# A new order of operand preparation in a fused attention and feed-forward kernel, with the softmax scale on VectorE

**Profiler page.** The page is one execution under the profiler, slowest core; times in us unless marked ns, Lnnn a source line. Parts: engine busy times, 40 slices in busy tenths (PEclk is TensorE's granted clock), DMA queues, the critical chain, the costliest instruction groups (busy, mean ns, idle before and its releaser), DMA issues.

```text
span 1527.4 us, 19235 instructions
## 1 busy us (share of the span) xinstructions
PE 1451.1 (95%) x7440; PEld 1200.6 (79%) x7440; DVE 798.3 (52%) x1102; ACT 434.3 (28%) x711; POOL 368.9 (24%) x306
## 2 busy tenths in 40 slices
PE   7979889989989989999999999999989999999998
PEld 5757667868868788888887888888978888888887
DVE  6665565565464553244323545454487555555550
ACT  4633332332331122343332222221212222222221
POOL 5672452352442210013454110101330000000000
PEclk9989899999999999999999999999989999999999
DMA  7634463544543465555434353433654333333430
GB/s 263 237 122 138 152 219 134 178 160 173 179 145 138 165 220 154 178 173 173 138 122 168 111 166 110 166 110 138 205 175 158 104 117 124 125 124 124 128 107 28
DMA packets 96412, 230.92 MB, mean 151 GB/s; under 512 B 9920, under 2 KB 16064, under 8 KB 92608
## 3 DMA queue, kind: packets, MB, share of 16 engines
q1 hardware_dynamic: 88688, 208.71, 40.4%
q10 hardware_dynamic: 7632, 20.97, 3.5%
HBM read 144.71 MB, written 84.93 MB: 150 GB/s over the span
## 4 chain that ended last, share of the span: by engine, by line
PE 78%; DVE 4%; DMA 3%; issue 1%; ACT 1%; SPq 1%; POOL 0%; ACTq 0%; DVEq 0%
PE bank L757 25%; PE bank L758 25%; PE bank L761 25%; PE bank L792 1%; PE bank L772 1%; DVE xop L1306 1%; DMA ab_dram<-ga_w 1%; DMA g_half<-gt 1%; DMA w3o_raw<-w3o_dram 1%; DMA g_dram<-gt 1%; DVE g_raw L1542 0%; PE bank L782 0%; DVE neg L1539 0%; DVE wab_ring L1306 0%; POOL wop L731 0%
## 5 line engine op out<-in xcount | busy, mean ns | idle before, releaser
L1496 DVE TENSOR_TENSOR gt<-bank,gt 128x512 f32<-128x512 f32 (+1 forms) x200 | 125.5, 636 | 199.8 <-PE bank L761 177.7
L757 PE MATMUL bank<-wo,g_hl 128*128 128x512 f32 x576 | 224.9, 390 | 1.8 <-DVE g_hl L1306 1.8
L758 PE MATMUL bank<-wo,g_hl 128*128 128x512 f32 x576 | 224.8, 390 | 0.0
L761 PE MATMUL bank<-wo,g_hl 128*128 128x512 f32 x576 | 224.6, 390 | 0.0
L757 PE MATMUL bank<-yop,wop 128*128 128x512 f32 x448 | 175.0, 391 | 1.9 <-ACT gt L1233 1.9
L761 PE MATMUL bank<-yop,wop 128*128 128x512 f32 x448 | 175.0, 391 | 0.0
L758 PE MATMUL bank<-yop,wop 128*128 128x512 f32 x448 | 175.0, 391 | 0.0
L1306 DVE TENSOR_TENSOR g_hl<-g_raw,g_hl 128x1024 fp32r<-128x1024 f32 x72 | 90.2, 1253 | 135.6 <-ACT g_hl L1248 135.6
L1248 ACT CAST g_hl<-g_raw 128x1024 fp32r<-128x1024 f32 x72 | 75.5, 1049 | 276.7 <-PE bank L761 245.7
L757 PEld LDWEIGHTS bank<-wo,g_hl 128*128 128x128 f32 x576 | 108.5, 188 | 24.6 <-issue 2.2
L761 PEld LDWEIGHTS bank<-wo,g_hl 128*128 128x128 f32 x576 | 108.5, 188 | 22.8
(11 more groups left out here) (152 smaller groups left out, 2604.9 us busy)
## 6 DMA issues: line engine op xcount, KB each, us to landing
g_dram<-gt SPq DMA_DIRECT2D x128, 256.0 KB, 2.4
g_raw<-g_dram SPq DMA_DIRECT2D x64, 512.0 KB, 4.1
wab_ring<-wab_dram SPq DMA_DIRECT2D x16, 1792.0 KB, 7.8
qk<-qkv SPq DMA_DIRECT2D x36, 512.0 KB, 5.4
ab_raw<-ab_dram SPq DMA_DIRECT2D x72, 256.0 KB, 2.8
vh<-qkv SPq DMA_DIRECT2D x36, 256.0 KB, 3.6
y_dram<-y_out ACTq DMA_DIRECT2D x9, 1024.0 KB, 4.1
yb<-y_dram SPq DMA_DIRECT2D x18, 512.0 KB, 6.8
```

The lines of the kernel that those rows point to most:

```text
L757: nc.tensor.matmul(dst, stat(HI), mov(HI), start=first, stop=False, skip_group_check=onto)
L758: nc.tensor.matmul(dst, stat(LO), mov(HI), start=False, stop=False, skip_group_check=onto)
L761: return nc.tensor.matmul(dst, stat(HI), mov(LO), start=False, stop=last, skip_group_check=onto)
L1496: return nc.vector.tensor_tensor(tile(n, i, dst), bank[BANKS_XYZ[i % 2][k]][:, 0:width(n)], tile(n, i, src), ALU.add)
```

**Starting point.**

| what | value |
|---|---|
| median of 3 runs | 1529.63 us (1524.59 to 1530.86) |
| the profiled execution's own time | 1529.21 us |
| its span | 1527.4 us |
| mean granted TensorE clock | 0.979 |
| PE busy | 1451.1 us (95%) |
| DVE busy | 798.3 us (52%) |
| ACT busy | 434.3 us (28%) |
| POOL busy | 368.9 us (24%) |
| PE's share of the chain that ended last | 78% |

**Task.**

```python
# attention over chunks of 64 keys: q, k, v are (8, 8, 576, 64)
scores = scale * np.matmul(q_c, k_c.transpose(0, 1, 2, 4, 3))      # scale = 1/8
scores = scores - np.max(scores, axis=-1, keepdims=True)
attn = np.exp(scores)
attn = attn / (np.sum(attn, axis=-1, keepdims=True) + 1e-09)
x = np.matmul(attn, v_c)           # laid out as (4608 tokens, 512)
# first feed-forward part: w1, w2 (512, 1024), w3 (1024, 1024), w_out (1024, 512)
a = x @ w1
b = x @ w2
x = (a * b @ w3) @ w_out
# second part: w_in (512, 2048), w_out (2048, 512), alpha (2048)
h = x @ w_in
g = np.maximum(h, 0.0) + alpha * np.minimum(h, 0.0)
out = g @ w_out
```

**Patch.** In the prologue and phase A: the softmax scale and the block sums T1 and T2 go from GpSimd to VectorE; splits and sums are placed differently around each block change; TensorE transposes the probabilities two products later, and issues the next step's product 1 before the attention product; the first two weight tiles are loaded into two buffers instead of one after the other; the splits of weight tiles 4 to 7 come earlier in a step; loads of w3o and of a*b are issued at other steps. In phase B: the loads of y for later blocks, of w_out and of the first four g tiles are issued from ScalarE's queue instead of SyncE's, w_out gets seven raw buffers instead of four, and the last stage's buffers trade places. The rest of the diff moves these functions and their waits with them.

```diff
--- before.py
+++ after.py
@@ -91,6 +91,10 @@
         b, i = divmod(c, 4)
         return b, (0, 2, 1, 3)[i] if b < LAST else (0, 2)[i]
+    def raw_set(f):
+        return f % 2 if f < 4 else 1
     def ring_use(f):
         return f // 2 % 2
@@ -148,11 +152,11 @@
         gt = [at(f"gt{i}", 184 + 8 * i, [4, TOK]) for i in range(2)]
-        wo_raw = [at(f"wo_raw{i}", op_at[i] + 4, [2, TOK]) for i in range(4)]
-        wo2_at = [8 * i if i < 5 else 144 + 8 * (i - 5) for i in range(STEPS)]
+        wo_raw = [at(f"wo_raw{i}", op_at[i] + 4, [2, TOK]) for i in range(OPS)]
+        wo2_at = [8 * i if i < 5 else 114 + 8 * (i - 5) for i in range(STEPS)]
         wo2 = [at(f"wo2_{i}", wo2_at[i], [2, 2, TOK], F32R) for i in range(STEPS)]
         g_raw = [at(f"g_raw{i}", 98 + 4 * i, [2, TOK]) for i in range(G_SLOTS)]
-        g_hl_at = [114 + 8 * i if i < 3 else 168 + 8 * (i - 3) for i in range(O_SLOTS)]
+        g_hl_at = [144 + 8 * i for i in range(O_SLOTS)]
         g_hl = [at(f"g_hl{i}", g_hl_at[i], [2, 2, TOK], F32R) for i in range(O_SLOTS)]
         neg = at("neg", 200, [2, TOK])
         o_sb = [at(f"o_sb{i}", 184 + 8 * i, [TS, TOK]) for i in range(2)]
@@ -463,6 +450,7 @@
             load_raw(2)
             load_wab(0)
             load_raw(3)
+            load_wab(1)
             sp.dma_start(alpha_sb[:, :], alpha).then_inc(alpha_loaded, 16)
             for s in range(2 * FA):
                 if s + RAW_SLOTS < 2 * FA:
@@ -472,11 +460,10 @@
 ...
                         load_v(c + 1)
-                if s in (4, 8, 12):
-                    load_wab(s // 4)
-                    if s == 8:
-                        store_wab(1)
+                if s in (6, 9):
+                    load_wab(s // 3)
             load_qk(5)
+            store_wab(1)
             store_wab(3)
             for s in range(A_STEPS):
@@ -498,17 +485,17 @@
                     store_wab(7)
                 if s % 2 == 0 and s >= 6 and s + 3 < A_STEPS:
                     load_ring(s + 3)
-                if s == FA * LAST + 1:
+                if s == FA * LAST:
                     for f in range(FA):
                         load_w3o(f)
-                if s == FA * LAST + 2:
+                if s == FA * LAST + 4:
                     for m in range(AB_RAW):
                         load_ab(m)
             store_ab(A_STEPS - 1)
             for m in range(AB_RAW, TILES):
                 load_ab(m)
                 if m == 4 * FA:
-                    load_y(0)
+                    load_y()
                 if m == 6 * FA:
                     load_w(0)
                     load_w(1)
@@ -641,43 +594,34 @@
                 nc.gpsimd.memset(probs_t[i][:, :, :, :], 0.0).then_inc(probs_t_zeroed, 1)
             pool.wait_ge(probs_t_zeroed, 2)
             build(0)
+            wab_sums(0)
+            wab_sums(1)
             for c in range(PROLOGUE_COUPLES):
-                wab_sums(c)
-                pool.wait_ge(wab_summed, 4 * c + 4)
+                wab_split_lo(c)
+                pool.wait_ge(wab_lo, c + 1)
                 build(c + 1)
-                wab_split_lo(c)
-            x_t1(0)
-            x_t2(0)
+                if c < 2:
+                    wab_sums(c + 2)
             x_t3(0)
             x_t4(0)
-            for i in range(2):
-                scale(2 * PROLOGUE_COUPLES + i)
             for s in range(A_STEPS):
                 n, f = divmod(s, FA)
-                if n < LAST and f == (7 if n < LAST - 1 else 3):
-                    x_t2(n + 1)
-                if softmax_in(s) is not None:
-                    for i in range(2):
-                        scale(2 * softmax_in(s) + i)
+                if n < LAST and f == FA - 1:
+                    x_t3(n + 1)
                 if scores_after(s) is not None:
                     if s == 0:
-                        pool.wait_ge(probs_ready, 2 * PROLOGUE_COUPLES + 2)
+                        pool.wait_ge(xt4_made, 1)
                     else:
                         pool.wait_ge(ab2_made, s)
                     if n and f == 0:
-                        pool.wait_ge(xt3_made, n + 1)
+                        pool.wait_ge(xt4_made, n + 1)
                     if s == 4:
                         pool.wait_ge(wab_summed, 28)
                     build(scores_after(s))
-                if n < LAST and f == (5 if n < LAST - 1 else 1):
-                    x_t1(n + 1)
-                if n and f == 0:
-                    x_t4(n)
                 ab2(s)
                 if n < LAST and f == FA - 1:
-                    x_t3(n + 1)
+                    x_t4(n + 1)
                 if s in (0, 2, 3, 4):
                     wab_sums({0: 4, 2: 5, 3: 6, 4: 7}[s])
@@ -851,17 +795,17 @@
                 a_product(0, j)
             for s in range(A_STEPS):
                 follows = s + 1 < A_STEPS
-                if attend_in(s) is not None:
-                    transpose_probs(attend_in(s))
                 a_product(s, 3)
                 if follows:
                     a_product(s + 1, 0)
+                if attend_in(s) is not None:
+                    transpose_probs(attend_in(s))
                 a_product(s, 4)
                 a_product(s, 5)
+                if follows:
+                    a_product(s + 1, 1)
                 if attend_in(s) is not None:
                     attend(attend_in(s))
-                if follows:
-                    a_product(s + 1, 1)
                 a_product(s, 6)
                 if follows:
                     a_product(s + 1, 2)
 ...
                     if c < PROLOGUE_COUPLES and s == TRANSPOSE_AT[c] // 4:
                         for i in range(2):
                             copy_probs(2 * c + i)
-                if s in (2, 6, 10, 13):
-                    wab_split_hi((2, 6, 10, 13).index(s))
+                if s in (2, 3, 8, 11):
+                    wab_split_hi((2, 3, 8, 11).index(s))
                 if s == FA:
                     for r in range(4):
                         keep_w3o(r)
@@ -1086,13 +1034,12 @@
                         store_w3o(r)
 ...
             x_hi(0, B21)
             for r in range(4, FA):
                 keep_w3o(r)
+            x_hi(0, B22)
             x_hi(0, T3)
-            x_hi(0, B22)
             x_hi(0, T4)
             for r in range(4, FA):
                 store_w3o(r)
@@ -1128,38 +1075,39 @@
             a_p1(0)
             for s in range(A_STEPS):
                 n, f = divmod(s, FA)
+                if n and f == 0:
+                    x_hi(n, T4)
                 if softmax_in(s) is not None:
                     exp(2 * softmax_in(s))
                     if s + 1 < A_STEPS:
                         a_p1(s + 1)
                     exp(2 * softmax_in(s) + 1)
                 else:
+                    if s + 1 < A_STEPS:
+                        a_p1(s + 1)
                     if attend_in(s) is not None:
                         for i in range(2):
                             copy_probs(2 * attend_in(s) + i)
-                    if s + 1 < A_STEPS:
-                        a_p1(s + 1)
-                if n and f == 0:
-                    x_hi(n, T4)
                 if n < LAST and f == FA - 2:
                     x_hi(n + 1, B11)
                 if attend_in(s) is not None:
                     for i in range(2):
                         keep_x(2 * attend_in(s) + i)
-                if n < LAST and f == FA - 1:
+                if n < LAST and f == FA - 2:
                     x_hi(n + 1, T2)
                     x_hi(n + 1, T1)
+                if n < LAST and f == FA - 1:
                     x_hi(n + 1, B21)
                     x_hi(n + 1, T3)
                     x_hi(n + 1, B22)
-                if s in (1, 2, 3, 5):
-                    wab_split_hi({1: 4, 2: 5, 3: 6, 5: 7}[s])
-                if n == LAST and 2 <= f < 6:
-                    w3o_hi(2 * f - 4)
-                    w3o_hi(2 * f - 3)
-                if n == LAST and f >= 6:
-                    ab_hi(2 * f - 12)
-                    ab_hi(2 * f - 11)
+                if s in (1, 2, 3, 4):
+                    wab_split_hi(s + 3)
+                if n == LAST and 3 <= f < 7:
+                    w3o_hi(2 * f - 6)
+                    w3o_hi(2 * f - 5)
+                if n == LAST and f == FA - 1:
+                    for m in range(4):
+                        ab_hi(m)
             def put_y(g):
 ...
+                act.wait_ge(yop_lo[T4], n)
+                act.wait_ge(t2_made, n)
+                if n == 1:
+                    act.wait_ge(wop_lo, STEPS)
+                act.wait_ge(y_stored[0], 16 * (n + 1))
+                act.dma_start(yb[0][:, :, :], y_dram[2 * n][:, 0:2, :]).then_inc(yb_loaded[0], 16)
+                if n < LAST:
+                    act.wait_ge(y_stored[1], 16 * (n + 1))
+                    act.dma_start(yb[1][:, :, :], y_dram[2 * n + 1][:, 0:2, :]).then_inc(yb_loaded[1], 16)
```

(145 more changed lines are left out.)

6 lines of the change are left out of this document (3 added, 3 removed).

**Forecast.** TensorE was taken to bound the kernel, busy for 1451.1 of 1527.4 us. Gains of 9, 4, 6, 3 and 2 us sum to 24 us, the added scale counted as nothing, giving 1506 us, range 1487 to 1528 us.

**After the run.** About level: a run takes 0.22% less time than it did.

The changed kernel takes 1524.55 us (median of 20 runs, 1521.24 to 1527.92), against 1527.48 us (1523.86 to 1532.32) for the kernel before, timed beside it. The ratio is 0.9978, with a 95% interval of 0.9969 to 0.9988: faster by 0.22%, some 3.4 us, where 24 us were forecast. The profiled execution has a span of 1526.1 us and a mean granted clock of 0.982.

A forecast was written before the change was run, and what follows sets the result against it.

The forecast's parts named there:

- within 0.5%: Whole kernel: the outcome that the time changes by no more than 0.5% either way; chance 0.13.
- TensorE's 76 us of idle time and its lowered clock: Whole kernel: the change can win only TensorE's 76 us of idle time and what a lowered clock costs.
- The clock's share: Loss to lowered clock: about 7 us at 80 to 110, 10 at 145 to 200, 5 at 1110 to 1140 us.
- Off the path I count it as nothing: Scale on VectorE: 28 times 0.7 to 0.8 us, 21 us of added work, counted as costing no time.
- I expect 9 of its 16 us back: Entry into phase A, 80 to 110 us: T1 and T2 made before the prologue ends win 9 us.
- The stretch of weight tiles 4 to 7: Phase A, 145 to 200 us: the one-buffer load chain stays, its splits come earlier; gain 4 us.
- A third of the waits at block changes: Block changes: twelve operand waits sum to 19.3 us; splitting T2 and T1 a step earlier wins 6 us.
- The waits for the scaled probabilities: PE's 6.1 us of these waits go with the later transpose; 3 us counted as not yet counted.
- The rival: Phase A: 2 us wait in each of 14 couples loses 28 us, giving 1534 us; slower by over 0.5%: 0.10.
- The second half of that rival: Phase A: VectorE makes its results later, part of the strongest way to a slower end.
- Phase B's end: End of phase B: a gain of 2 us.

**Why the prediction was wrong.**

The time of 1524.55 us lay inside the range of 1487 to 1528 us and on the side that was forecast, but the gain was some 3 us and not 24; "within 0.5%", which is what came, had a chance of 0.13. The main cause, shown by runs: two parts of the change cost about what the others win. The softmax scale on VectorE costs about 17 us in the changed kernel (with the scale alone put back on GpSimd it took 1507.4 us), and about 14 us when it is the only thing moved in the kernel before (1541.3 against 1527.4 us). The place that the change gives the keys in GpSimd's prologue, behind a subtraction that waits for ScalarE, costs about 10 us (1513.2 us with that order alone undone). With both undone the kernel took 1495.2 us, 2.1% below the kernel before: what is left of the change wins 32 us, more than the 24 that were forecast for all of it. That the losses came out so near to the gains, and the time inside the range, is luck.

Point by point:

- That TensorE's 76 us of idle time and its lowered clock are all there is to win was right. The clock's share, 7, 10 and 5 us in three stretches, was taken over the whole stretch, idle time included; over PE's busy time alone the same granted clocks give about 5, 8 and 4 us.
- "Off the path I count it as nothing", of the scale on VectorE, is the step that failed most. The reasoning took the mean: VectorE a little over half busy. But the work sits in the odd steps, between sums that TensorE waits for, and there VectorE has no gap for 6 us; nearly every second step then paid a wait of about 1 us for the product a*b (10.7 us in all, 0.2 us with the scale back), and the operands of the next block came later by the same push (6.9 us of waits, 3.0 with the scale back). The size was near for the scale by itself, 21.8 us for 28 of them, where 21 were forecast, but left out what it meets: in every step with a softmax a small addition under the softmax sum, beside a product on GpSimd, takes 0.6 us longer than alone. In one step VectorE needed 7.7 us from its first sum to the product a*b in place of 5.7, which is more than two times 0.69.
- "I expect 9 of its 16 us back" at the entry into phase A failed with the wrong sign. T1 and T2 were indeed made earlier in the program, and from the last matmul of the prologue to ScalarE's copy of phase A's first product it took 11.0 us in place of 15.9, a gain of 5; TensorE's wait of 6.8 us there stayed (6.9 us), now for that copy. But the prologue ended 20.1 us later, so the copy came at 113.23 us in place of 97.95. The forecast looked at what the prologue would hand over, not at what the new work in it would stand in front of: keys behind a subtraction (9.1 us of the 15.3, by the run with the keys first), and, by the trace alone, the copy of the probabilities behind T1.
- The stretch of weight tiles 4 to 7 was put at 4 us and gave about 16: from that copy in the first step to the one in the eighth it took 82.9 us in place of 98.9. It is not that the late entry only gave the loads time to catch up: with the keys first the entry came 9 us sooner, and these steps took 82.6 us. The chain of loads did stay, but in the kernel before ScalarE waited 11.3 and 10.6 us for two of them with exponentials and a copy of probabilities behind in its program, and 4.3 us at most in the changed one, where the subtraction that frees the buffer comes earlier in a step. The forecast counted these waits for probabilities elsewhere. No run put the old places back, so this cause is read from the traces.
- A third of the waits at block changes was to go, 6 us. From 200 to 480 us PE's waits for operands fell from 19.3 to 6.9 us, three new waits of 2.1 us for another sum of VectorE took back 6.4, and that leaves the 6 us forecast; but the waits for the product a*b, 7.4 us, ate them, and PE was busy no longer than before (259.4 against 260.7 us). With the scale back that stretch had 270.6 us. The mechanism was right and worth more than forecast; the scale hid it.
- The waits for the scaled probabilities, counted at 3 us, did go (0.5 us left). The later transpose is hardly the reason: with TensorE's old order back in the changed kernel they were 2.8 us, and that kernel ran 10 us faster than the changed one.
- The rival, 2 us of wait for the copied probabilities in each of 14 couples, did not happen: one wait of 6.0 us, in the prologue. The wait of 5.0 us on which it was built came, by the trace, behind ScalarE's wait for a weight tile. The second half of that rival, that VectorE makes its results later, did happen; it was tied to the wrong release.
- Phase B's end was put at 2 us. From the copy of phase A's last step to the last matmul it took 953.1 us in place of 955.0: about as forecast, of which the output product, 391.1 us in place of 394.7, won more and the part before it lost some.

**What to carry to other kernels.**

The mean busy share of an engine says little on whether work may be added to it. Look at the timeline of one step that gets the work, and count the gap between its start and the next result that the bottleneck engine asks for; two times 0.7 us was too much on an engine busy for 57% (160.8 of the 280 us from 200 to 480 us, in the kernel before), because it was full in just that step: in one softmax step of the kernel before, VectorE worked from 119.72 to 125.88 us with one gap of 0.18 us, before any scale was put there. Count there also what the work meets on the engine beside it: beside GpSimd's work the same multiply took 0.92 to 2.59 us in place of 0.69.

On engines that run a fixed program, ask of each thing moved earlier what now stands behind it. Work that waits for another engine should stand behind work that could run at once: the keys could be laid out at 19.7 us and were laid out at 31.3.

When several changes come as one, a result near zero can be large gains and losses. Undoing one part at a time found a kernel faster by 2.1%.

**What the runs showed of the hardware that was not expected.**

A VectorE instruction on 8 numbers a row, the added constant under the softmax sum, takes 0.17 us by itself. In the changed kernel the second one of each of phase A's 13 steps with a softmax took 0.75 to 0.77 us; one ran from 164.84 to 165.61 us, while GpSimd's product of two tiles in memory ran from 164.29 to 165.58 us. With the scale on GpSimd, where the two no longer meet, all 26 took 0.17 us. The scale itself, a product of two tiles in memory, took 2.54 to 2.59 us four times in place of 0.69 when it was the only thing moved in the kernel before: one from 221.58 to 224.12 us, beside a sum on GpSimd from 221.24 to 223.58 us. The Trainium skill, page "SBUF — State Buffer", section "SBUF: two separate sides", says that VectorE and GpSimd share a pair of ports under an exclusive lock: of a GpSimd instruction and one of VectorE in a two-port mode, or with two inputs from SBUF while GpSimd's reads it, the first to start holds the pair for its whole length and the other waits. The traces agree: the small instruction ends as GpSimd's does, and the scale, which has two such inputs, ends 0.5 us after it. Which mode the small instruction has, the trace does not show.

Short waits go with a lower clock. In the prologue the granted clock over the first 80 us was 1.00 in the kernel before, where the longest wait behind the start was 1.6 us, and 0.94 in the changed one, with waits of 5.6, 3.1 and 1.9 us; with the keys first, which took away the waits for the keys, it was 0.97. From 30 to 60 us, where the two longest are, it was 1.00, 0.83 and 0.94. So of 80 us, PE's busy time fell from 66.94 us in the kernel before to 59.65 us in the changed one, and part of what stayed busy was at the lower of its two levels.
